# All lags behind the first layer one slot shorter, and the first projection last in TensorE's slot

### Which function is being tuned?

```python
def _attn_ref(q, k, v, agents):              # N=12480, C=128, 49 agents
    agent_v = sm(agents, k) @ v              # sm: softmax of the scaled scores
    return sm(q, agents) @ agent_v

def _moe_ref(x, w_in, w_out, a, b):          # w_in 128x2048, w_out 2048x128
    h = x @ w_in
    P = a[0] + a[1]*h + a[2]*h**2 + a[3]*h**3
    Q = 1.0 + abs(b[0])*abs(h) + abs(b[1])*h**2
    return (P / (Q + 1e-6)) @ w_out

def _moe2_ref(x, w_in, w_out, s, b):
    r = maximum(x @ w_in, 0.0)
    return (s * r*r + b) @ w_out
```

### What does the change do?

LAG_OUT1 goes from 4 to 3, LAG_HID2 from 13 to 12, LAG_SQ with it from 14 to 13, LAG_OUT2 from 15 to 14. In TensorE's slot, the block of the first projection moves from behind the first hidden matmuls to the end of the slot. The copies of x1 and the making of x1_lo get a lag of their own, LAG_X1 = LAG_OUT1 + 1 = 4, so they stay in the slot in which they were. The text of the moved block does not change. COLSUM_SLOT goes from 5 to 4 with LAG_HID2.

```diff
-LAG_OUT1 = 4
+LAG_OUT1 = 3
+LAG_X1 = LAG_OUT1 + 1
 LAG_NEG = 2
-LAG_HID2 = 13
+LAG_HID2 = 12
 LAG_SQ = LAG_HID2 + 1
-LAG_OUT2 = 15
+LAG_OUT2 = 14
 COLSUM_SLOT = LAG_HID2 - 8
...
-assert Q_STEPS <= LAG_HID2
+assert Q_STEPS <= LAG_HID2 + 1
...
                     mm.then_inc(h1_ready, 1)
-                if runs(first, LAG_OUT1):
-                    po = (j - LAG_OUT1) % PAIRS
...
-                        nc.tensor.matmul(x, wout1_sb[:, 2 * po + 1, :], u[:, 1, :],
-                                         start=False, stop=(po == PAIRS - 1)).then_inc(out1_done, 1)
                 if first < LAG_HID2:
...
                 if runs(first, LAG_HID2) and turns:
                     pe.wait_ge(q_att_ready, tile(0, 2))
                     hidden2(1)
+                if runs(first, LAG_OUT1):
+                    po = (j - LAG_OUT1) % PAIRS
...
+                        nc.tensor.matmul(x, wout1_sb[:, 2 * po + 1, :], u[:, 1, :],
+                                         start=False, stop=(po == PAIRS - 1)).then_inc(out1_done, 1)
...
-                if runs(first, LAG_OUT1) and last_of_tile(j, LAG_OUT1):
-                    par = (j - LAG_OUT1) % BODY // PAIRS
-                    act.wait_ge(out1_done, at(1 - LAG_OUT1))
-                    if first >= LAG_OUT1 + PAIRS:
-                        act.wait_ge(x1_lo_ready, tile(LAG_OUT1, 0))
+                if runs(first, LAG_X1) and last_of_tile(j, LAG_X1):
+                    par = (j - LAG_X1) % BODY // PAIRS
+                    act.wait_ge(out1_done, at(1 - LAG_X1))
+                    if first >= LAG_X1 + PAIRS:
+                        act.wait_ge(x1_lo_ready, tile(LAG_X1, 0))
                     nc.scalar.activation(x1[:], acc1[:, 0:TILE], ACT.Copy).then_inc(x1_ready, 1)
                     nc.scalar.activation(x1_hi[:, par, :], acc1[:, 0:TILE], ACT.Copy).then_inc(x1_hi_ready, 1)
...
-                if runs(first, LAG_OUT1) and last_of_tile(j, LAG_OUT1):
-                    par = (j - LAG_OUT1) % BODY // PAIRS
-                    pool.wait_ge(x1_ready, tile(LAG_OUT1, 1))
-                    pool.wait_ge(x1_hi_ready, tile(LAG_OUT1, 1))
+                if runs(first, LAG_X1) and last_of_tile(j, LAG_X1):
+                    par = (j - LAG_X1) % BODY // PAIRS
+                    pool.wait_ge(x1_ready, tile(LAG_X1, 1))
+                    pool.wait_ge(x1_hi_ready, tile(LAG_X1, 1))
                     nc.gpsimd.tensor_tensor(x1_lo[:, par, :], x1[:], x1_hi[:, par, :].bitcast(F32), ALU.subtract).then_inc(x1_lo_ready, 1)
```

More of the change, by code:

```diff
@@ L486, in slot @@
                     mm.then_inc(h1_ready, 1)
-                if runs(first, LAG_OUT1):
-                    po = (j - LAG_OUT1) % PAIRS
[L489 to L507, removed]
-                                         start=False, stop=(po == PAIRS - 1)).then_inc(out1_done, 1)
-                    else:
-                        nc.tensor.matmul(x, wout1_sb[:, 2 * po + 1, :], u[:, 1, :],
-                                         start=False, stop=(po == PAIRS - 1)).then_inc(out1_done, 1)
                 if first < LAG_HID2:
@@ L569, in slot @@
                     hidden2(1)
+                if runs(first, LAG_OUT1):
+                    po = (j - LAG_OUT1) % PAIRS
+                    gb = (j - LAG_OUT1) % G_BUFS
+                    pe.wait_ge(g_ready, at(1 - LAG_OUT1))
+                    if first == LAG_OUT1:
+                        pe.wait_ge(wout1_landed, 16)
+                        pe.wait_ge(aw_lo_ready, 4)
+                    if first == LAG_OUT1 + PLAIN:
+                        pe.wait_ge(wout1_hi_ready, 1)
+                        pe.wait_ge(wout1_neg_hi_ready, 1)
+                        pe.wait_ge(wout1_neg_lo_ready, 1)
+                    if po == 0 and first - LAG_OUT1 >= PAIRS:
+                        pe.wait_ge(x1_hi_ready, tile(LAG_OUT1, 0))
+                    x, u = acc1[:, 0:TILE], ubuf[:, (j - LAG_OUT1) % U_BUFS]
+                    nc.tensor.matmul(x, wout1_sb[:, 2 * po, :], u[:, 0, :], start=(po == 0), stop=False)
+                    if is_split(first, LAG_OUT1):
+                        pe.wait_ge(*neg_made(tile, j, LAG_OUT1))
+                        nc.tensor.matmul(x, wout1_neg_hi[:, po, :], g_neg[:, gb, :], start=False, stop=False)
+                        nc.tensor.matmul(x, wout1_neg_lo[:, po, :], g_neg[:, gb, :], start=False, stop=False)
+                        pe.wait_ge(glo_ready[gb], ring_count(tile, j, LAG_OUT1))
+                        nc.tensor.matmul(x, wout1_hi[:, po, :], g_lo[:, gb, :],
+                                         start=False, stop=(po == PAIRS - 1)).then_inc(out1_done, 1)
+                    else:
+                        nc.tensor.matmul(x, wout1_sb[:, 2 * po + 1, :], u[:, 1, :],
+                                         start=False, stop=(po == PAIRS - 1)).then_inc(out1_done, 1)
             run_slots(pe, slot)
```

### Where does the old version spend its time?

One profiled execution on the slowest core, in us unless ns is written; L12 is line 12 of the kernel. 1 busy time (PEld: TensorE's weight loads), 2 busy tenths in 40 slices (PEclk: granted clock), 3 DMA queues, 4 the chain that ended last, 5 costly groups with the idle time before them and its releaser, 6 DMA issues.

```text
span 1198.3 us, 16132 instructions
## 1 busy us (share of the span) xinstructions
PE 1182.3 (99%) x4597; PEld 806.9 (67%) x4597; DVE 1061.0 (89%) x1131; ACT 1079.8 (90%) x1325; POOL 657.1 (55%) x497
## 2 busy tenths in 40 slices
PE   8999999999999999999999999999999999999998
PEld 2777666666666666666666666666666666666665
DVE  3699999999999999999999999999999999999940
ACT  4499999999999999999999999999999999999963
POOL 0031466556656656665664665566566566556565
PEclk9889999999999999999999999999999999999999
DMA  8830334434334334334434343343343344343330
GB/s 329 332 99 25 87 95 99 101 98 107 91 98 105 92 98 103 94 98 98 102 95 98 98 98 97 100 107 90 99 100 95 101 98 98 98 98 101 97 83 16
DMA packets 65348, 126.51 MB, mean 106 GB/s; under 512 B 7401, under 2 KB 61481, under 8 KB 63401
## 3 DMA queue, kind: packets, MB, share of 16 engines
q0 software_dynamic: 28224, 48.18, 22.6%
q1 hardware_dynamic: 37096, 78.00, 17.4%
HBM read 23.42 MB, written 6.39 MB: 25 GB/s over the span
## 4 chain that ended last, share of the span: by engine, by line
PE 93%; DVE 2%; ACT 2%; DMA 1%; issue 1%; ACTq 0%; SPq 0%; DVEq 0%
PE acc L564 28%; PE acc L501 13%; PE hid L537 8%; PE hid L538 7%; PE hid L536 7%; PE hid L484 7%; PE hid L485 7%; PE acc L507 4%; PE acc L505 4%; PE acc L504 4%; PE hid L394 1%; PE acc L418 1%; PE acc L438 1%; DVE work L815 1%; DVE work L827 1%
## 5 line engine op out<-in xcount | busy, mean ns | idle before, releaser
L889 POOL TENSOR_TENSOR work<-work 128x960 f32<-128x960 f32 x208 | 370.6, 1782 | 292.1 <-DVE g_neg L808 152.8
L564 PE MATMUL acc<-work,wout_sb 128*128 128x480 f32 x832 | 368.4, 566 | 0.1
L845 DVE SCALAR_TENSOR_TENSOR work<-work,coef 128x960 f32<-128x960 f32 x208 | 252.6, 1214 | 18.8 <-ACT work L671 18.7
L815 DVE TENSOR_TENSOR work<-work,hid 128x960 f32<-128x960 f32 x208 | 239.1, 1149 | 33.9 <-ACT work L643 31.0
L827 DVE SCALAR_TENSOR_TENSOR work<-work,coef_den 128x960 f32<-128x960 f32 x208 | 260.7, 1253 | 0.0
L820 DVE SCALAR_TENSOR_TENSOR work<-work,coef,hid 128x960 f32<-128x960 f32 x208 | 252.5, 1214 | 6.5
L668 ACT ACTIVATE work<-hid 128x960 f32<-128x960 f32 x208 | 205.3, 987 | 44.9 <-PE hid L538 44.8
L906 POOL DMA_DIRECT2D g_lo<-g_neg x196 | 172.0, 878 | 127.9 <-DMA g_lo<-work 93.3
L484 PE MATMUL hid<-q_att,aw_hi 113*128 113x480 f32 x416 | 224.3, 539 | 2.0 <-DVE work L820 2.0
L564 PEld LDWEIGHTS acc<-work,wout_sb 128*128 128x128 f32 x832 | 156.9, 189 | 102.8 <-issue 89.5
L643 ACT ACTIVATE work<-hid,coef 128x960 f32<-128x960 f32 x208 | 225.0, 1082 | 0.0
(11 more groups left out here) (105 smaller groups left out, 1169.3 us busy)
## 6 DMA issues: line engine op xcount, KB each, us to landing
g_lo<-work SPq DMA_DIRECT2D x196, 240.0 KB, 2.2
g_lo<-g_neg POOLq DMA_DIRECT2D x196, 240.0 KB, 3.2
outT<-y_out SPq DMA_DIRECT2D x26, 240.0 KB, 2.0
work<-v SPq DMA_DIRECT2D x6, 1024.0 KB, 9.2
work<-qT SPq DMA_DIRECT2D x12, 480.0 KB, 3.5
work<-kT SPq DMA_DIRECT2D x5, 1024.0 KB, 7.1
w_in_sb<-w_in SPq DMA_DIRECT2D x2, 1024.0 KB, 13.3
wout_sb<-w_out SPq DMA_DIRECT2D x2, 1024.0 KB, 10.0
```

Of the source, the lines that this page charges most:

```text
L564: mm = nc.tensor.matmul(acc2[:, 0:TILE], wout2_sb[:, 2 * po + c, :], rbuf[:, (j - LAG_OUT2) % R_BUFS, c, :], start=(po == 0 and c == 0), s ...
L815: nc.vector.tensor_tensor(u, u, h, ALU.mult).then_inc(v_ready, 1)
L845: nc.vector.scalar_tensor_tensor(out=u, in0=u, scalar=A0, in1=q, op0=ALU.add, op1=ALU.mult).then_inc(g_ready, 1)
L889: nc.gpsimd.tensor_tensor(r, r, r, ALU.mult).then_inc(sq_ready, 1)
```

### How fast was the old version?

| | before |
|---|---|
| median of 3 runs | 1199.21 us |
| the profiled execution's own time | 1200.28 us |
| its span in the profile | 1198.3 us |
| TensorE (PE) busy | 1182.3 us, 99% |
| ScalarE (ACT) busy | 1079.8 us, 90% |
| VectorE (DVE) busy | 1061.0 us, 89% |
| GpSimd (POOL) busy | 657.1 us, 55% |
| mean granted TensorE clock | 0.991 |

### What was predicted before the run?

TensorE was taken to bound the steady part; about 3.7 us idle in each of 24 tiles and about 3 us in one more made 92 us, less 2 saved at the start: 1289 us, range 1262 to 1322.

### What happened to the run time?

Change in run time: +10.7%.

The changed kernel takes 1328.15 us, median of 4 runs (1325.99 to 1330.92), beside 1200.59 us for the kernel before, median of 4 runs: a ratio of 1.1068, 95% interval 1.105 to 1.1085. It is slower by 127.6 us. The range given, 1262 to 1322 us, does not hold it.

A forecast was written before the change was run, and what follows sets the result against it.

The forecast's parts named there:

- The deadline of x1_lo: Second layer needs x1_lo one slot earlier, at 618.12; made behind GpSimd's softmax division, it would be 4.0 us late.
- The wait: About 3.7 us of TensorE idle in each of 24 tiles with a division, the next projection's wait for x1_hi included.
- The one more tile: One tile beyond the 24 with a division: about 3 us of TensorE idle.
- The clock: An idle TensorE may be granted a lower clock for a while; widens the range's upper end, no size given.
- The moved projection: The next tile's projection waits for x1_hi; counted inside the sum of TensorE idle, no size of its own.
- The saving from shorter lags: Only at the start, where VectorE sets the pace and TensorE has 2.9 us free: 2 us saved.
- The other side: Idle other engines run ahead enough for x1_lo to arrive in time; only the shorter start shows, near 1197 us.

### Why was the prediction right in kind and wrong in size?

**The main cause.** The changed kernel is 127.6 us slower mostly because the second layer asks for x1_lo before GpSimd has made it, in 25 of 26 tiles, and TensorE stands still for it. With x1_lo made ahead of the DMA issue and the softmax division in GpSimd's slot, and nothing else altered, the changed kernel took 1217.52 instead of 1328.15 us: 110.6 us of the loss. Giving the second layer its slot back took 104 us away.

**The deadline of x1_lo, said to move 6.7 us ahead of a producer that cannot follow: right.** In the changed kernel x1_lo was still bound to VectorE's reciprocal and the division in front of it, and TensorE stood 3.03 us for it in the tile read. The prediction left out the accumulating DMA that GpSimd issues ahead of the division: its issue ended only 0.26 us before the division began, so by these rows x1_lo would have been late without the wait for the reciprocal too.

**The wait, put at 3.7 us per tile with that for x1_hi in it: right.** Averages over the steady tiles give some 3.2 us in the slot of x1_lo and 0.34 us in the slot before, together 3.5. The one more tile, put at about 3 us, lost 1.0.

**The clock: the step that failed.** The prediction named a lower clock only as something that widens the upper end, and put nothing for it into the sum. In the tile read the granted clock fell to 0.50 as the wait ended, and the matmuls behind it took 1.49 us longer; the clock fell behind this wait in each of the 24 tiles. With the wait filled by 13 extra matmuls the clock stayed at 1.00 and the kernel took 1296.09 us: 32.1 us less, with more work on TensorE, and inside the range of 1262 to 1322 us. Added to the forecast of 1289 us, this term makes 1321, at the upper end; the next one carries the time out of the range.

**The moved projection, from which only the wait for x1_hi was counted: incomplete.** It also stood, before, between the first hidden matmuls and the transposes of the query weights, and covered part of the time that ScalarE needs until it has copied the result, q_att. Gone from there, TensorE stands waiting for q_att, and the two slots with the turn of the query weights take 0.39 us more per tile, some 9 us in all. With the projection back in its place and at its old lag, and x1_lo early, the time fell from 1217.52 to 1197.22 us, and the steady tile took 42.46 us, as before the change. This also shows that the move bought nothing.

**The saving from shorter lags, put at 2 us and at the start alone: too small and at the wrong end, without weight.** The kernel with the short second lags, x1_lo early and the projection unmoved ran in 0.9963 of the time before, 4.5 us less, and its gain stands at the end: from the first hidden matmul of the last pair to the end of the last matmul it took 49.9 us instead of 52.8. In the changed kernel this stretch took 48.2 us, a gain that the waits outweigh.

The sum by what was measured: 24 tiles at 3.2 of wait, 0.34 for x1_hi, 1.49 of clock and 0.39 for q_att, 5.4 us each, are 130 us, with 1.0 in the one more tile and less 4.5: 126.6, against 127.6. Of the 92 us of waits forecast, 86 came. The 38 us by which the forecast loss of 90 us was too small are the clock (36 us by this sum, 32.1 by the run with the wait filled) and the turn (9 us), less what the waits and the saving were off.

**The other side, in which idle engines run ahead until x1_lo is in time:** it did not happen. They cannot start on a tile's hidden matmuls before TensorE makes them, and x1_lo hung on those of the slot just before.

### What carries over to other kernels?

A lag is a promise to every consumer of what it delays: before one is cut, follow each of its products through the order of the engine that makes it, and compare the end with the new time of need. A small operation that others wait for belongs in front of long ones in the list of an engine that runs it in order; here that alone decided over 110 us. And a wait on a TensorE that is otherwise full is not priced by its length alone: look at the granted clock and the spacing of the matmuls behind it. Here a wait of 3.03 us cost 1.49 us more in the matmuls behind it.

### What did the runs show of the hardware?

More work made the kernel faster: 312 extra matmuls in waits of about 3 us took 32.1 us off, as the granted clock stayed at 1.00 instead of falling to 0.50 behind the wait, in the tile shown from 642 us to between 645 and 646. GpSimd's records of back-to-back operations split their time unevenly. The division and x1_lo took 1.40 and 1.37 us before, and 0.50 and 2.10 us in the changed kernel: 2.7 and 2.6 us together, so only their sum can be compared.
